# Routing between attention and experts: codes picked inside the loop, slot one-hots made tile by tile on VectorE, bounds read before x, eight transpositions of x moved

**Profiler page.** How to read it: one execution, slowest core, us unless ns; L and a number is a source line. 1 busy time by engine, 2 the same in 40 slices (tenths; PEclk the granted TensorE clock), 3 DMA queues, 4 the chain that set the end, 5 groups by cost and what they waited for, 6 DMA issues and landing times.

```text
span 466.2 us, 8128 instructions
## 1 busy us (share of the span) xinstructions
PE 443.0 (95%) x2877; PEld 398.9 (86%) x2878; DVE 265.7 (57%) x423; ACT 193.7 (42%) x306; POOL 94.7 (20%) x104
## 2 busy tenths in 40 slices
PE   8999995799999999999999992999999999999997
PEld 7898894698989898989898981998899889889985
DVE  6886967562929292929292925975344345525401
ACT  1244330245454545454545433876336244633400
POOL 5257632401414141414141410000000000000000
PEclk9999999789999999999999996899999999999999
DMA  8999951280747565746567405300000010000001
GB/s 302 403 408 376 350 218 46 69 287 33 264 188 257 195 247 206 259 191 257 193 240 299 157 22 177 117 0 17 30 25 0 22 45 0 12 33 22 0 24 45
DMA packets 27416, 70.35 MB, mean 151 GB/s; under 512 B 3136, under 2 KB 3136, under 8 KB 27392
## 3 DMA queue, kind: packets, MB, share of 16 engines
q1 hardware_dynamic: 22416, 57.68, 33.6%
q0 software_dynamic: 2816, 9.18, 5.3%
q10 hardware_dynamic: 2160, 3.18, 1.8%
HBM read 59.27 MB, written 10.75 MB: 150 GB/s over the span
## 4 chain that ended last, share of the span: by engine, by line
PE 90%; DMA 4%; DVE 2%; POOL 1%; issue 1%; SPq 1%; ACT 0%; POOLq 0%; DVEq 0%
PE bank L1026 25%; PE bank L1028 25%; PE bank L1027 25%; PE bank L955 2%; PE bank L965 2%; PE bank L944 2%; PE bank L931 2%; PE bank L973 2%; DMA kv_sb<-in_kv_dram 2%; PE bank L1037 2%; PE bank L980 1%; PE bank L1096 1%; DMA keep<-y_dram 1%; POOL slot_col L410 1%; DMA x_tok<-x_dram,slots 1%
## 5 line engine op out<-in xcount | busy, mean ns | idle before, releaser
L1026 PE MATMUL bank<-xh,wh 128*128 128x256 f32 x256 | 73.2, 286 | 2.4 <-issue 2.4
L794 DVE TENSOR_TENSOR wl<-raw,wh 128x1024 fp32r<-128x1024 f32 x64 | 73.4, 1219 | 1.9 <-ACT wh L497 1.9
L1027 PE MATMUL bank<-xl,wh 128*128 128x256 f32 x256 | 73.2, 286 | 0.0
L1028 PE MATMUL bank<-xh,wl 128*128 128x256 f32 x256 | 73.2, 286 | 0.0
L497 ACT ACTIVATE wh<-raw 128x1024 fp32r<-128x1024 f32 x64 | 61.7, 1052 | 1.5 <-issue 1.5
L1026 PEld LDWEIGHTS bank<-xh,wh 128*128 128x128 f32 x256 | 49.9, 195 | 3.0 <-issue 2.7
L1026 PE MATMUL bank<-wh,hh 128*128 128x512 f32 x128 | 50.6, 396 | 0.0
L1027 PEld LDWEIGHTS bank<-xl,wh 128*128 128x128 f32 x256 | 49.8, 195 | 0.3
L1027 PE MATMUL bank<-wl,hh 128*128 128x512 f32 x128 | 49.9, 390 | 0.0
L1028 PE MATMUL bank<-wh,hl 128*128 128x512 f32 x128 | 49.9, 390 | 0.0
L1028 PEld LDWEIGHTS bank<-xh,wl 128*128 128x128 f32 x256 | 49.9, 195 | 0.0
(11 more groups left out here) (161 smaller groups left out, 840.6 us busy)
## 6 DMA issues: line engine op xcount, KB each, us to landing
raw<-in_w_dram SPq DMA_DIRECT2D x64, 512.0 KB, 6.6
qk_sb<-in_qk_dram SPq DMA_DIRECT2D x12, 512.0 KB, 7.8
kv_sb<-in_kv_dram SPq DMA_DIRECT2D x12, 512.0 KB, 6.9
x_dram<-keep ACTq DMA_DIRECT2D x12, 256.0 KB, 6.1
keep<-y_dram SPq DMA_DIRECT2D x12, 256.0 KB, 4.9
out_dram<-o_sb SPq DMA_DIRECT2D x12, 256.0 KB, 2.0
raw<-in_w_k_dram SPq DMA_DIRECT2D x4, 512.0 KB, 9.9
raw<-in_w_v_dram SPq DMA_DIRECT2D x4, 512.0 KB, 7.5
```

Of the source, the lines that this page charges most:

```text
L794: dve.tensor_tensor(parts[1 - p][1][:, c, :], raw[:, c, :], parts[1 - p][0][:, c, :].bitcast(F32), ALU.subtract).then_inc(s["part_l"], 1)
L1026: pe.matmul(ps, lhsT=a_high, rhs=b_high, start=start, stop=False)
L1027: pe.matmul(ps, lhsT=a_high, rhs=b_low, start=False, stop=False)
L1028: return pe.matmul(ps, lhsT=a_low, rhs=b_high, start=False, stop=stop)
```

**Old kernel.**

| what | before |
|---|---|
| median of 3 runs | 467.52 us (466.86 to 469.54) |
| the profiled execution's own time | 468.0 us |
| its span in the profile | 466.2 us |
| PE busy | 443.0 us (95%) |
| PE weight loads | 398.9 us (86%) |
| DVE busy | 265.7 us (57%) |
| ACT busy | 193.7 us (42%) |
| POOL busy | 94.7 us (20%) |
| chain that ended last: PE / DMA / DVE / POOL / issue | 90% / 4% / 2% / 1% / 1% |

**Task.**

```python
logits = np.einsum('bsd,de->bse', x, w_gate)           # x: 2 x 768 tokens of 512, E = 8
local_gate = 1 / (1 + np.exp(-np.einsum('bsd,de->bse', x, w_local).squeeze(-1)))
for b in range(B):
    prev_e = -1
    for s in range(S):
        fresh_e = int(np.argmax(logits[b, s]))
        if s == 0 or local_gate[b, s] < 0.5:
            e = fresh_e
        else:
            e = prev_e if prev_e >= 0 else fresh_e
        prev_e = e
        ls = logits[b, s] - logits[b, s].max()
        p = np.exp(ls)
        p /= p.sum() + 1e-09
        h = np.maximum(x[b, s] @ w1[e], 0.0)
        out[b, s] = p[e] * (h @ w2[e])
```

**Change tried.** The codes of tiles 0 to 9 are picked in the iteration of tile 10, those of tiles 10 and 11 one tile at a time, the last straight from PSUM; expert numbers are coded backwards, so that a maximum serves. The transpositions of x of the last eight tiles leave the loop; they stand between the routing's products on TensorE, in the place of three groups of warming transpositions, their copies follow the loop on ScalarE, and their stores are issued by SyncE. The one-hots are made by one VectorE instruction per tile, the column's with its value, and GpSimd's products go. TensorE reads the first expert's bounds and waits for its weights ahead of the first transpositions of x, the second half of which is copied and split in two halves; the experts' loop on TensorE is written out eight times.

```diff
+        def xT_of(t):
+
+            return xT[t % 2] if t < NT - HELD else keep[:, t, :].rearrange("p (a b) -> p a b", a=HP)
+
+        def x_rows(t):
+
+            j = t - (NT - HELD)
+            return keep[:, t, :] if j < 0 else kv_sb[j // 2][:, j % 2, :]
...
+        def x_bank(t):
+
+            return psX if t < NT - HELD else (psO, psS1, psS0)[(t - (NT - HELD)) % 3]
...
+            for t in range(NT - HELD, NT):
+                sp.wait_ge(s["keep_done"], FIRST + t + 1)
+                sp.dma_start(x_dram[t * P:(t + 1) * P, :], x_rows(t)).then_inc(s["x_stored"], 16)
...
-            iota(iota_e[:, :], [[1, E]], 0, 0)
-            iota(iota_tok[:, :, :], [[E * P, NT], [1, E]], 2 * E, E)
+            iota(iota_e[:, :], [[-1, E]], E - 1, 0)
+            iota(iota_tok[:, :, :], [[E * P, NT], [-1, E]], 2 * E - 1, E)
...
-
-            def per_token(x, b):
-                return x[:, b * NC:(b + 1) * NC].unsqueeze(2).to_broadcast([P, NC, COLS])
-
-            pool.wait_ge(s["value_done"], 1)
-            for b in range(B):
-                pool.wait_ge(s["col_hit_done"], b + 1)
-                pool.tensor_tensor(slot_col[:, b * NC:(b + 1) * NC, :], col_hit[:, b * NC:(b + 1) * NC, :], per_token(value, b),
-                                   ALU.mult).then_inc(s["slot_col_done"], 1)
...
-                act.activation(xT[t % 2], by(psO[:, :], HP), ACT.Copy).then_inc(s["xT_done"], 1)
+                act.activation(xT_of(t), by(psO[:, :], HP), ACT.Copy).then_inc(s["xT_done"], 1)
...
-                act.activation(keep[:, t, :], psX[:, :], ACT.Copy).then_inc(s["keep_done"], 1)
+                act.activation(x_rows(t), x_bank(t)[:, :], ACT.Copy).then_inc(s["keep_done"], 1)
...
-                if t > 0:
+                if t - 1 in range(NT - HELD):
...
-                if t > 0:
+                if t - 1 in range(NT - HELD):
                     store_x(t - 1)
-            keep_copy(NT - 1)
-            store_x(NT - 1)
+            for t in range(NT - HELD, NT):
+                keep_copy(t)
...
-            for a in range(2):
-                x_high(0, a)
+            x_high(0, 0)
+            act.wait_ge(s["x_part"], 1)
+            act.activation(xh[:, 0:XC, P:PAIR], by(psL[:, 0:XC * P], XC), ACT.Copy).then_inc(s["xh_part"], 1)
+            act.wait_ge(s["x_ps_done"], 2)
+            act.activation(xh[:, XC:KD, P:PAIR], by(psU[:, 0:XC * P], XC), ACT.Copy).then_inc(s["xh_done"], 1)
...
+            def pick_tiles(n):
+
+                dve.wait_ge(s["mu_in"], 16)
+                dve.tensor_scalar(omu_sb[:, :, :], mu_sb[:, :, :], -1.0, 1.0, ALU.mult, ALU.add).then_inc(s["omu_done"], 1)
+                dve.memset(tile_max[:, 0:1], 0.0)
+                dve.memset(tcum[:, 0:1], 0.0)
+                dve.wait_ge(s["zeros_done"], 3)
+                dve.wait_ge(s["iotas_done"], 13)
+                dve.wait_ge(s["logits_done"], FIRST + n)
+                lg = logits[:, 0:n, 0:E]
+                dve.scalar_tensor_tensor(out=fresh[:, 0:n], in0=logits[:, 0:n, E:E + 1].rearrange("p n o -> p (n o)"), scalar=0.0,
+                                         in1=first[:, 0:n], op0=ALU.is_lt, op1=ALU.max)
+                link(dve.tensor_reduce(mx[:, 0:n], lg, AX_X, ALU.max))
+                link(dve.tensor_tensor(cand[:, 0:n, :], lg, mx[:, 0:n].unsqueeze(2).to_broadcast([P, n, E]), ALU.is_equal))
+                link(dve.tensor_tensor(cand[:, 0:n, :], cand[:, 0:n, :], iota_tok[:, 0:n, :], ALU.mult))
+                link(dve.tensor_reduce(code[:, 0:n], cand[:, 0:n, :], AX_X, ALU.max))
+                link(dve.tensor_tensor(code[:, 0:n], code[:, 0:n], fresh[:, 0:n], ALU.mult))
+
+            def pick_tile(n, lg):
+
+                assert n % NC > 0
+                dve.scalar_tensor_tensor(out=fresh_tok[:, :], in0=lg[:, E:E + 1].to_broadcast([P, E]), scalar=0.0,
+                                         in1=iota_tok[:, n, :], op0=ALU.is_lt, op1=ALU.mult)
+                link(dve.tensor_reduce(mx[:, n:n + 1], lg[:, 0:E], AX_X, ALU.max))
+                link(dve.scalar_tensor_tensor(out=cand[:, n, :], in0=lg[:, 0:E], scalar=mx[:, n:n + 1], in1=fresh_tok[:, :],
+                                              op0=ALU.is_equal, op1=ALU.mult))
+                dve.tensor_reduce(code[:, n:n + 1], cand[:, n, :], AX_X, ALU.max).then_inc(s["code_done"], 1)
...
+                if t == NT - 2:
+                    pick_tiles(NT - 2)
+                if t == NT - 1:
+                    dve.wait_ge(s["logits_done"], FIRST + NT - 1)
+                    pick_tile(NT - 2, logits[:, NT - 2, :])
+
+            dve.wait_ge(s["code_done"], 1)
+            dve.wait_ge(s["logits_ps"], NT)
+            pick_tile(NT - 1, psL[:, 0:E + 1])
             logits_copy(NT - 1)
-            dve.wait_ge(s["mu_in"], 16)
-            dve.tensor_scalar(omu_sb[:, :, :], mu_sb[:, :, :], -1.0, 1.0, ALU.mult, ALU.add).then_inc(s["omu_done"], 1)
-
-
-            dve.memset(tile_max[:, 0:1], 0.0)
-            link(dve.memset(tcum[:, 0:1], 0.0))
             dve.wait_ge(s["logits_done"], FIRST + NT)
-            dve.wait_ge(s["zeros_done"], 3)
-            dve.wait_ge(s["iotas_done"], 13)
-            lg = logits[:, :, 0:E]
-            link(dve.tensor_reduce(mx[:, :], lg, AX_X, ALU.max))
-            mxb = mx[:, :].unsqueeze(2).to_broadcast([P, NT, E])
-            link(dve.tensor_tensor(cand[:, :, :], lg, mxb, ALU.is_equal))
-            dve.scalar_tensor_tensor(out=fresh[:, :], in0=logits[:, :, E:E + 1].rearrange("p n o -> p (n o)"), scalar=0.0,
-                                     in1=first[:, :], op0=ALU.is_lt, op1=ALU.max)
-            link(dve.scalar_tensor_tensor(out=cand[:, :, :], in0=cand[:, :, :], scalar=-float(E), in1=iota_tok[:, :, :],
-                                          op0=ALU.mult, op1=ALU.add))
-            link(dve.tensor_reduce(code[:, :], cand[:, :, :], AX_X, ALU.min))
-            dve.tensor_tensor(code[:, :], code[:, :], fresh[:, :], ALU.mult).then_inc(s["code_done"], 1)
-            dve.tensor_tensor(shifted[:, :, :], lg, mxb, ALU.subtract).then_inc(s["exp_in"], 1)
+            dve.tensor_tensor(shifted[:, :, :], logits[:, :, 0:E], mx[:, :].unsqueeze(2).to_broadcast([P, NT, E]),
+                              ALU.subtract).then_inc(s["exp_in"], 1)
...
             dve.wait_ge(s["onehot_done"], 1)
             dve.tensor_tensor_scan(upto[:, :], same[:, :], onehot[:, :], 0.0, ALU.mult, ALU.add).then_inc(s["upto_done"], 1)
...
                 link(dve.tensor_reduce(rank[:, :], flat(placed_in[:, :, :]).rearrange("p (e n) -> p n e", e=E), AX_X, ALU.add))
-            link(dve.tensor_single_scalar(over[:, :], rank[:, :], 7, ALU.arith_shift_right))
+            dve.tensor_single_scalar(over[:, :], rank[:, :], 7, ALU.arith_shift_right)
+            link(dve.tensor_tensor(back_off[:, :], back[:, :], rank[:, :], ALU.subtract))
             dve.scalar_tensor_tensor(out=row[:, :], in0=over[:, :], scalar=-float(P), in1=rank[:, :],
                                      op0=ALU.mult, op1=ALU.add).then_inc(s["row_done"], 1)
-            link(dve.tensor_tensor(col[:, :], over[:, :], colbase[:, :], ALU.add))
+            dve.tensor_tensor(col[:, :], over[:, :], colbase[:, :], ALU.add).then_inc(s["col_done"], 1)
+            dve.scalar_tensor_tensor(out=value[:, :], in0=over[:, :], scalar=float(P), in1=back_off[:, :],
+                                     op0=ALU.mult, op1=ALU.add).then_inc(s["value_done"], 1)
+
+            def row_hit(n):
+                dve.tensor_scalar(slot_row[:, n, :], iota_row[:, :], row[:, n:n + 1], None, ALU.is_equal).then_inc(s["slot_row_done"], 1)
+
+            def col_hit(n):
+                dve.tensor_scalar(slot_col[:, n, :], iota_row[:, 0:COLS], col[:, n:n + 1], value[:, n:n + 1], ALU.is_equal,
+                                  ALU.mult).then_inc(s["slot_col_done"], 1)
+
             dve.wait_ge(s["row_done"], 1)
-            dve.tensor_tensor(value[:, :], back[:, :], row[:, :], ALU.subtract).then_inc(s["value_done"], 1)
-
-            for b in range(B):
-                dve.tensor_tensor(col_hit[:, b * NC:(b + 1) * NC, :], iota_row[:, 0:COLS].unsqueeze(1).to_broadcast([P, NC, COLS]),
-                                  col[:, b * NC:(b + 1) * NC].unsqueeze(2).to_broadcast([P, NC, COLS]), ALU.is_equal).then_inc(s["col_hit_done"], 1)
-                dve.tensor_tensor(slot_row[:, b * NC:(b + 1) * NC, :], iota_row[:, :].unsqueeze(1).to_broadcast([P, NC, P]),
-                                  row[:, b * NC:(b + 1) * NC].unsqueeze(2).to_broadcast([P, NC, P]), ALU.is_equal).then_inc(s["slot_row_done"], 1)
+            row_hit(0)
+            row_hit(1)
+            dve.wait_ge(s["col_done"], 1)
+            dve.wait_ge(s["value_done"], 1)
+            for n in range(NT):
+                col_hit(n)
+                if n + 2 < NT:
+                    row_hit(n + 2)
             dve.wait_ge(s["slots_ps"], 1)
```

(145 more changed lines are left out.)

**Effect.** The edit saved 1.3% of the run time.

The changed kernel takes 461.99 us (median of 4 runs, 459.68 to 462.04) where the kernel before, run beside it, takes 468.26 us (466.86 to 469.54). The ratio is 0.9866, with a 95% interval of 0.9841 to 0.9890: 6.3 us faster. The profiled execution took 461.96 us, its span is 460.2 us, 6.0 us shorter than before.

What follows compares the result with a forecast made beforehand. The prediction took a chain of waits through one engine at a time, with TensorE busy behind it, as the bound: 2.5, 1.6, 1.9 and 1.7 us sum to 7.7 us, less 0.4 us, giving 460.2 us, range 457 to 464.

Steps and rivals of the forecast that it cites:

- The loop: Attention loop: one group of four transpositions fewer in each late iteration was to take 2.5 us off the chain.
- The end: End of the attention loop, behind its late iterations: about 0.2 us of the loop's 2.5 us was counted here.
- The cap: Four late iterations with a state update: VectorE idles only 0.32 us, so each saves 0.32 us, not 0.49 us.
- The pick: Behind the loop: one tile's pick, four steps of about 0.2 us, replaces nine steps and a warming transposition; some 1.6 us.
- the experts' start: Before the first expert's products: bounds read ahead save 1.08 us, halved last copies of x about 0.6 us; 1.7 us.
- The one-hots: Routing: 24 short VectorE steps, some 3.7 us, and one small product replace a stretch of 5.05 us; gain 1.9 us.
- like-for-like replacement of the warming transpositions: Routing's waits on TensorE: the moved groups take the place of the warming transpositions; no cost was set for this.
- the 0.4 us given back for late stores and less warming: Before the experts: x stores may end after the slots and fewer warming transpositions precede the experts; 0.4 us lost.
- The strongest way to no gain: First expert: some 75 products at 0.21 us, taken as half speed, cost 0.1 us more each; 467.5 us, no chance given.

**Why the prediction was right, and where its sum was off.**

The main cause of the 6.3 us is that four pieces came off one chain behind which TensorE stays busy: 2.73 us in the attention loop, 1.47 us at the pick of the codes, 1.48 us between the first x and the first product, and 0.94 us at the one-hots. Losses of 0.7 us on the way left 5.96 us at the first product, and the profiled span ended 6.0 us earlier. Undoing a part alone took the gain of its stage back: with seven groups of transpositions back in the loop, the loop took 57.05 us instead of 54.28 us; with all codes picked behind it, the stretch behind the last logits took 2.28 us instead of 1.16 us; with the old start of the experts, x to first product took 3.16 us instead of 1.67 us. The times of these three kernels were 463.64, 463.4 and 464.12 us beside 466.85 us of the kernel before, ratios of 0.9915, 0.9932 and 0.9933 where the changed kernel has 0.9866. The last two are clear of noise, and about 3.1 us each, more than their stages; so the stages show the size of the pieces, and the times only their direction.

The loop, forecast 2.5 us, gave 2.73 us, and the closeness is partly luck. The prediction let VectorE, idle only 0.32 us an iteration, cap the saving of the four late iterations at that, and counted 0.2 us at the end. The four late iterations fell by the whole 0.49 us, from 5.58 to 5.09 us, 1.95 us in all instead of 1.3 us. The end, from the last of these iterations to the last logits, gave nothing and cost 0.13 us: the transposition that had filled the time of the copy of the logits was gone, and TensorE waited.

```profile
66.38 1.03 PE L1024 MATMUL bank<-wg_sb,keep 128*128 128x9 f32 x8 [0.42 <-DVE logits L696]
```

The cap did not hold because VectorE became faster. Its product of the old state shows it, first before the change, then after it (timelines; the product on GpSimd, POOL, starts earlier since ScalarE no longer copies x ahead of the copy that it waits for):

```profile
61.95 2.35 POOL L390 TENSOR_TENSOR wl<-raw,wh 128x1024 fp32r<-128x1024 f32 x1 [1.75 <-ACT wh L457]
62.62 2.23 DVE L663 TENSOR_TENSOR dstate<-state,qscale 128x512 f32<-128x512 f32 x1
```

```profile
20.00 0.68 DVE L677 TENSOR_TENSOR dstate<-state,qscale 128x512 f32<-128x512 f32 x1
...
58.77 2.36 POOL L410 TENSOR_TENSOR wl<-raw,wh 128x1024 fp32r<-128x1024 f32 x1 [1.26 <-ACT wh L468]
...
60.24 1.44 DVE L677 TENSOR_TENSOR dstate<-state,qscale 128x512 f32<-128x512 f32 x1
```

With GpSimd idle it takes 0.68 us; started while a GpSimd product runs, it ends about 0.55 us after that product's end, in both kernels. So 2.23 us became 1.44 us when the GpSimd product came earlier, and with seven groups put back in the loop it took 2.23 us again. The Trainium skill, page "SBUF — State Buffer", section "Who interferes with whom", says that a VectorE instruction with two SBUF inputs contends with a GpSimd instruction that reads SBUF, and calls the shared pair of ports an exclusive lock; the traces agree, with 0.68 us alone and 2.23 us behind the product.

The pick, forecast 1.6 us, gave 1.47 us; the experts' start, forecast 1.7 us, gave 1.48 us. Both were right in mechanism and nearly in size.

The one-hots are the mis-sized term: forecast 1.9 us, measured 0.94 us. I took every short step as 0.16 us, a sixth of one large row comparison's 0.95 us, and 24 of them as 3.7 us (24 times 0.16 us is 3.8 us). The row steps do take 0.16 us. The column steps take 0.22 us, though they are narrower (96 columns instead of 128): they compare and multiply by the value, and I had priced them by a row of another operation. So 24 steps take 4.6 us. With the large instructions put back alone the stage took 6.28 us instead of 5.33 us, but the time was 460.27 us beside 466.85 us, a ratio of 0.9854 against 0.9866, so this piece is shown in the chain only.

The step left out of the sum is the clock between code and one-hots. I saw the moved groups as a like-for-like replacement of the warming transpositions. The granted clock fell to 0.50 at 69 us, the two groups ahead of the rank products took 1.90 us where the kernel before had its warming in 1.09 us, and the stage lost 0.64 us. With seven warming transpositions added in the waits around the pick the clock stayed at 1.00 and the stage took 3.83 us. Over all eight profiled kernels the stage took 3.83 and 3.88 us where the clock was full, and 4.45 to 4.83 us in the six where it was at 0.50 ahead of the rank products, also in one that had plain warming there. So the clock is shown to be the cause of the loss. Why it fell is not shown. The ten warming transpositions that had filled the pick's wait are gone, and the logits' products of the last two tiles follow with none between; but the clock fell, at 70 us, also with seven groups back in the loop and transpositions between these products again.

Of the 0.4 us given back for late stores and less warming, the stores cost nothing: the gather starts 0.86 us after the slots with early stores and with late ones. The clock did cost something: at 0.50 the first two transpositions of the second half of x took 0.70 us, and x to first product 1.67 us, where the kernel with seven groups back in the loop, at full clock there, took 0.45 us and 1.41 us. The first products ran slowly in both kernels, from about 93.2 to 96.6 us before and from 85.85 to 89.6 us after, for much the same loss.

The strongest way to no gain, a whole first expert at half speed, did not come: the slow stretch lasted under 4 us.

What stays open is the few tenths to 2 us by which single runs differ. Two sources are seen in the eight profiled executions. The second state update starts between 12.09 and 13.15 us, ahead of the stages that the change moves. From first product to end 373.6 to 375.6 us pass, though the work there is the same but for the loop's form, and the stretch at half clock behind the first product lasts from none (373.6 us) to 6 us (375.2 us). The Trainium skill, page "TensorE: Matmul & The Clock Gate", section "What's actually happening", calls the number of slow matmuls at a kernel's start run-variable for one and the same kernel. One run of the changed kernel took 459.68 us where the other three took 462.0 us; no trace of it was taken, and its mean granted clock, 0.978, is that of the profiled run too, so the clock is not shown to be the reason.

**What to carry to other kernels.**

Where a short serial stage stands ahead of a long busy one, sum its chain stage by stage, cut both traces at the same marks, and expect the stages' gains to add up; the total time moves by up to 2 us for other reasons, so one small piece is seen in its stage and not in the time. Where filler work is moved or replaced, look at what the filler did for TensorE's granted clock in each single wait, not in the stage as a whole. Split a large instruction into many only after pricing each kind of short one by a row of its own operation and size; and a chain that names a late store is only a suspect until the distance that it would stretch has been compared with a run where the store is early.

**What the runs showed of the hardware.**

The granted clock fell to 0.50 at 69 us in the changed kernel although TensorE's longest wait in the 5 us ahead of it was about 0.4 us and it was busy 1.52 of 2.00 us from 66 to 68 us. With 4 and 3 transpositions added in those waits (1.96 of 2.00 us busy) it stayed at 1.00. Waits and busy time alone do not tell when it falls. The kernel before kept 1.00 until 79 us, through a wait of 0.69 us and this window:

```profile
70.00:72.00 2.00, 1.31 (x12) 1.08 (x12) 1.60 (x11) 0.60 (x1) 0.00 (x0) 1.00 0.39 137
```

And in the kernel with 36 warming transpositions ahead of the first x, which is the same up to there, the clock fell before its last logits ended (66.75 us), and not 1.7 us behind them as in the changed kernel:

```profile
66.00:68.00 2.00, 2.00 (x13) 1.69 (x13) 1.12 (x7) 0.27 (x1) 0.00 (x0) 0.59 0.00 0
```

A transposition of the identity pays for the clock: 36 of them, at 0.50 for all but the last microsecond, took 6.72 us, 0.19 us each, and 20 at full clock took 2.37 us, 0.12 us each.
